# A gated linear recurrence and two feed-forward layers on one core: one list for the whole order of work

### Which function is being tuned?

```python
mag = np.sqrt(a_re * a_re + a_im * a_im)
scale = np.minimum(mag, 0.999) / (mag + 1e-06)
a_re_n, a_im_n = (a_re * scale, a_im * scale)
for t in range(S):
    new_re = ar * S_re - ai * S_im
    new_im = ar * S_im + ai * S_re
    S_re, S_im = (new_re + kv, new_im)
    y[:, :, t] = np.einsum('bhd,bhde->bhe', q[:, :, t], S_re)
# MoE 1: (silu(x @ w_gate) * (x @ w_val)) @ w_out      384 -> 1536 -> 384
# MoE 2: maximum of x @ w1, x @ w2, x @ w3, @ w_out    384 -> 768 -> 384
```

### Which lines change?

The two functions that gave the order of a slot, and the loops over slots on each engine, are replaced by one list, `order`, for the whole kernel, written out without a hardware loop. In it the phases of the second slot (`d1` on) stand at the start of the first slot, their squares and `d0` ahead of it; the phases of the third slot are begun in the middle of the first slot (`a0`, `d0`, `a1`) and ended at the start of the second; the second slot's phases and products use temporaries of their own, in `h1`. The phases of the fourth slot stand 4.2 places behind the start of the third slot, behind its first fills. Later slots have their phases and factors where the running value of `turned` or the start of the slot puts them. ScalarE loads no activation table ahead of `a1` and `a2` in early places; it also builds the masks, which GpSimd built before. VectorE makes the rotations of the fourth slot too.

```diff
-def plan(moe, lag=0.0):
-    att += [(6.2, "d6"), (4.6, "bp"), (13.4, "pre"), (13.8, "c0"), (15.4, "c1"), (17.0, "c2"),
-            (22.0, "a0"), (22.6, "d0"), (22.65, "d1"), (23.0, "a1"), (24.1, "d2"), (24.2, "d3"), (24.3, "unit"),
-            (25.1, "a2"), (25.5, "d4"), (26.3, "d5")]
-def early_slot(p):
-    att += [(37.5, "a0"), (38.7, "d0"), (38.71, "d1"), (38.8, "a1"), (39.8, "d2"), (39.81, "d3"), (39.82, "unit"),
-            (39.83, "a2"), (39.84, "d4"), (39.85, "d5")]
+def phases(first):
+    steps = ((0.0, "a0"), (0.6, "d0"), (0.65, "d1"), (1.0, "a1"), (2.1, "d2"), (2.2, "d3"), (2.3, "unit"), (3.1, "a2"),
+             (3.5, "d4"), (4.3, "d5"))
+    return [(first + at, a) for at, a in steps]
+def factors(local, on_dve):
+    steps = [(local, "bp"), (local + 8.8, "pre"), (local + 9.2, "c0"), (local + 10.8, "c1"), (local + 12.4, "c2")]
+    return steps + ([(local + 12.45, "rk"), (local + 12.5, "rq")] if on_dve else [])
+def order(lag=0.0):
+    for p in range(EARLY):
+        put(p, early_attention(-40.0 * (EARLY - p)))
+        put(p, [(-40.0 * (EARLY - p) + at, a) for at, a in
+                ((0.1, "d1"), (0.2, "d2"), (0.3, "d3"), (0.4, "unit"), (2.5, "a2"), (2.6, "d4"), (2.7, "d5"))])
+    put(1, [(-60.0, "a0"), (-47.0, "d0"), (-46.9, "a1")])
+    start, turned = 0.0, 0.0
+    for p in range(EARLY, TOTAL):
+        shift = max(0.0, turned - start)
+        put(p, [(start + shift + at, a) for at, a in attention()])
+        length = sum(parts(f) for f in MOE_FILLS[p % QUADS])
+        if p + 1 < TOTAL:
+            first = max(turned + (4.2 if p == EARLY else 2.0), start - sum(parts(f) for f in MOE_FILLS[(p + 1) % QUADS]) + 22.0)
+            put(p, phases(first))
+            local = max(first + 10.6, start + shift + 4.6)
+            put(p, [(max(first + 5.1, start + shift + 6.2), "d6"), *factors(local, p + 1 <= LAST_ROTATED_BY_DVE)])
+            turned = local + (14.0 if p + 1 <= LAST_ROTATED_BY_DVE else 16.2)
+        start += length
...
+            build_masks()
+            for place, a in ((-1, "bp"), (-1, "pre"), (0, "a1")):
+                step(0, place, a)
+            for kind, p, a in order():
+                if kind == "att":
+                    step(0, p, a)
+                else:
+                    moe_fill(0, p, *a)
...
                 elif a == "a1":
-                    nc.scalar.preload_act_table_set("natural_log_exp_and_others")
+                    if p >= EARLY:
+                        nc.scalar.preload_act_table_set("natural_log_exp_and_others")
...
+            for p in range(1, TOTAL):
+                local_products(p)
+                if p > LAST_SCANNED_BY_DVE:
+                    scans(p)
+                if p > LAST_ROTATED_BY_DVE:
+                    turns(p)
```

More of the change, by code:

```diff
@@ L80, with score_steps @@
 LAG = 1.15
-N_DVE, N_DVE_PHASE, N_TURN, N_CHAIN = (12, 11), 10, 38, 23
+N_DVE = (12, 11)
 N_LEVELS, N_MK = 7, 6
-AHEAD = ("a0", "d0", "d1", "a1", "d2", "d3", "unit", "a2", "d4", "d5")
+TOTAL = B * SLOTS
+MOE_FILLS = [list(range(0, 25)), list(range(25, FILLS))]
+LAST_SCANNED_BY_DVE, LAST_ROTATED_BY_DVE = 2, 3
 def parts(f):
     return K1 // KM if F_O1 <= f < F_W else K2 // KM if f >= F_O2 else 1
-def score_steps(start, every, head):
-    at = [start + every * i for i in range(STEPS)] + [start + every * (STEPS - 1) + 1.0]
+def score_steps(start, every, head, scale=1.0):
+    at = [start + every * i for i in range(STEPS)] + [start + every * (STEPS - 1) + scale]
@@ L135, in early_slot @@
-def early_slot(p):
[L140 to L146, removed]
-    att += [(37.5, "a0"), (38.7, "d0"), (38.71, "d1"), (38.8, "a1"), (39.8, "d2"), (39.81, "d3"), (39.82, "unit"),
-            (39.83, "a2"), (39.84, "d4"), (39.85, "d5")]
-    for _, a in sorted(att, key=lambda x: x[0]):
-        yield p + (a in AHEAD), a
+    steps += [(at[i - 1] + (0.35 if i > 6 else -0.4) * scale, ("L", i)) for i in range(2, STEPS + 1)]
@@ new lines, in score_steps, with early_attention @@
+    steps += [(at[i - 1] + 0.3 * scale, ("Q", i)) for i in range(1, STEPS + 1)]
+    steps += [(at[i] + 0.9 * scale, ("D", i)) for i in range(STEPS)]
+    steps += [(at[i] - 0.05 * scale, ("B", i)) for i in range(1, 7)]
+    steps += [(at[5] + scale, "X")]
+    return steps
+def early_attention(start):
+    steps = [(0.5 + 1.2 * i, ("T", i)) for i in range(TURNS)]
+    steps += [(4.0, "M"), (4.1, "W"), (6.9, ("B", 0)), *score_steps(9.5, 3.4, 5.1, 3.4)]
+    steps += [(37.2, ("K", 0)), (37.3, ("K", 1)), (37.4, ("K", 2)), (38.5, "U"), (39.5, ("Y", 0)), (39.6, ("Y", 1))]
+    steps += [(5.2, "d6"), (17.75, "bp"), (18.55, "norm"), *((20 + 1.7 * i, ("scan", 2 ** i)) for i in range(6))]
+    steps += [(36.0, "pre"), (37.3, "c0"), (37.31, "c1"), (37.32, "c2"), (38.6, "rk"), (38.7, "rq")]
+    return [(start + at, a) for at, a in steps]
@@ new lines, in attention @@
+def attention():
+    steps = [(0.2, ("T", 0)), (0.6, ("T", 1)), (1.4, ("T", 2)), (2.2, ("T", 3)), (3.0, ("T", 4)), (3.8, ("T", 5))]
+    steps += [(2.6, "M"), (2.65, "W"), (5.0, ("B", 0)), *score_steps(5.5, 1.9, 3.0)]
+    return steps + [(21.2, ("K", 0)), (21.5, ("K", 1)), (21.9, ("K", 2)), (23.2, "U"), (24.9, ("Y", 0)), (25.5, ("Y", 1))]
+def phases(first):
+    steps = ((0.0, "a0"), (0.6, "d0"), (0.65, "d1"), (1.0, "a1"), (2.1, "d2"), (2.2, "d3"), (2.3, "unit"), (3.1, "a2"),
+             (3.5, "d4"), (4.3, "d5"))
+    return [(first + at, a) for at, a in steps]
@@ new lines, in factors, with put @@
+def factors(local, on_dve):
+    steps = [(local, "bp"), (local + 8.8, "pre"), (local + 9.2, "c0"), (local + 10.8, "c1"), (local + 12.4, "c2")]
+    return steps + ([(local + 12.45, "rk"), (local + 12.5, "rq")] if on_dve else [])
+def order(lag=0.0):
+    steps = []
+    def put(p, items):
+        steps.extend((at, ("att", p, a)) for at, a in items)
+    for p in range(EARLY):
[15 more added lines that the diff above has]
+        start += length
+    start = 0.0
+    for p in range(EARLY, TOTAL + QUADS):
+        for f in MOE_FILLS[p % QUADS]:
+            for i in range(parts(f)):
+                late = min(lag, 0.3) if F_O2 - 2 <= f < F_O2 or f == F_W - 1 else lag
+                steps.append((start + 0.5 + (late if i == parts(f) - 1 else 0), ("moe", p // QUADS - 1, (f, i))))
+                start += 1.0
+    return [x for _, x in sorted(steps, key=lambda x: x[0])]
@@ L241, in quad_of @@
             return p % QUADS
-        def has(b, p, a):
-            norm = isinstance(a, str) and a not in ("M", "W", "X", "U")
-            return not (isinstance(b, int) and norm and p + (a in AHEAD) + 1 >= SLOTS)
         def is_early(b, p):
-            return isinstance(b, int) and b == 0 and p < EARLY
+            return p < EARLY
         def second(b, p):
-            return is_early(b, p) and p == 1
+            return p == 1
         def planes_of(b, p):
@@ L265, in wait, with phase_value, on_dve_value, tmp_of @@
                 eng.wait_ge(s, value)
-        def ended(b, p, i):
-            return isinstance(b, int) and b == B - 1 and (p, i) > (SLOTS - 1, TR_PRE)
+        turn_order = [(p, {"bp": TR_BP, "pre": TR_PRE}.get(a) if isinstance(a, str) else
+                       {"T": 0, "K": TR_K, "Y": TR_Y}[a[0]] + a[1])
+                      for kind, p, a in order() if kind == "att" and (a in ("bp", "pre") or a[0] in ("T", "K", "Y"))]
+        turn_at = {(-1, TR_BP): 0, (-1, TR_PRE): 1, **{x: i + 2 for i, x in enumerate(turn_order)}}
         def tr_at(p, i):
-            return (p * TR_SLOT + i) % 2 if p >= 0 else i - TR_BP
+            return turn_at[p, i] % 2
         def tr_value(b, p, i):
-            if p < 0:
-                return 1
-            return b * (SLOTS * TR_SLOT // 2) + ((p * TR_SLOT + i + 2 - 2 * ended(b, p, i)) // 2 + 1)
+            return turn_at[p, i] // 2 + 1
+        def phase_value(b, p, n, i):
+            return i if p <= 1 else (p - 1) * n + i
+        def on_dve_value(b, p):
+            return 1 if p == 0 else p + 1
+        def tmp_of(b, p):
+            return tmp_early if second(b, p) else tmp
         def sc_value(b, p, i):
@@ L294, in last_y @@
         def last_y(eng, b, p):
-            if isinstance(b, int) and b == 0 and p == 0:
+            if p == 0:
                 return
@@ L406, in load_a @@
             def load_a(b, p):
-                rotated = max(p - 1, 0) if isinstance(b, int) and b == 0 and p <= EARLY else per_slot(b, p, 1, 0)
+                rotated = max(p - 1, 0) if p <= EARLY else per_slot(b, p, 1, 0)
                 for plane, src in enumerate((a_re, a_im)):
@@ L511, in step @@
                 if a == "bp":
-                    pe.wait_ge(local_ready, per_slot(b, p + 1, 1, 1))
+                    pe.wait_ge(local_ready[second(b, p + 1)], phase_value(b, p + 1, 1, 1))
                     wait(pe, tr_drained[tr_at(p, TR_BP)], tr_value(b, p, TR_BP) - 1)
@@ L631, in step @@
                     last.then_inc(tr_filled[tr_at(p, f)], 1)
[L633 to L638, removed]
             pe.wait_ge(eye, 1)
@@ L643, in _ @@
```

(134 more changed lines are left out.)

172 lines of the change are left out of this document (62 added, 110 removed).

### What does the profiler show before the change?

How to read it: one execution, slowest core, us unless ns; L and a number is a source line. 1 busy time by engine, 2 the same in 40 slices (tenths; PEclk the granted TensorE clock), 3 DMA queues, 4 the chain that set the end, 5 groups by cost and what they waited for, 6 DMA issues and landing times.

```text
span 1390.4 us, 30742 instructions
## 1 busy us (share of the span) xinstructions
PE 1254.2 (90%) x12128; PEld 793.7 (57%) x12128; DVE 836.4 (60%) x1221; ACT 547.8 (39%) x1136; POOL 544.8 (39%) x720
## 2 busy tenths in 40 slices
PE   0477689999999989999999989999999999999998
PEld 0366556665565556665565556665565556665555
DVE  7788767673958557673958547673858556341101
ACT  2534444545363344545353344534353343421100
POOL 3404082733646443733645443643645443000000
PEclk9996789999999999999999999999999999999999
DMA  3940101010010201010010201010010100000000
GB/s 84 238 139 19 42 12 41 13 36 27 2 43 3 64 8 40 14 36 26 2 43 3 59 13 40 15 36 26 2 43 3 49 13 1 10 2 18 0 0 17
DMA packets 55549, 44.59 MB, mean 32 GB/s; under 512 B 39904, under 2 KB 45280, under 8 KB 55392
## 3 DMA queue, kind: packets, MB, share of 16 engines
q1 hardware_dynamic: 51936, 37.76, 10.8%
q10 hardware_dynamic: 3456, 4.72, 0.9%
HBM read 37.75 MB, written 7.08 MB: 32 GB/s over the span
## 4 chain that ended last, share of the span: by engine, by line
PE 62%; POOL 14%; issue 10%; DVE 8%; ACT 3%; POOLq 1%; DMA 1%; DVEq 0%; SPq 0%; ACTq 0%
PE mo L493 17%; PE mo L479 16%; PE mo L486 14%; POOL chain_tmp L350 4%; POOL bp_tmp L374 3%; PE mo L500 3%; POOL un L351 3%; PE sc L571 2%; PE mo L508 2%; POOL bp L378 2%; PE sc L577 2%; POOL bp L377 2%; PE sc L600 1%; PE tr L590 1%; PE tr L537 1%
## 5 line engine op out<-in xcount | busy, mean ns | idle before, releaser
L493 PE MATMUL mo<-x2T,w_sb 128*128 128x384 f32 x864 | 298.2, 494 | 4.7 <-ACT x2T L675 4.7
L493 PEld LDWEIGHTS mo<-x2T,w_sb 128*128 128x128 f32 x864 | 157.8, 190 | 106.8 <-ACT x2T L675 7.1
L479 PE MATMUL mo<-xT,wv_sb 128*128 128x384 f32 x576 | 209.9, 501 | 0.0
L479 PE MATMUL mo<-xT,wg_sb 128*128 128x384 f32 x576 | 203.7, 490 | 0.0
L486 PE MATMUL mo<-h,wo_sb 128*128 128x384 f32 x576 | 198.5, 490 | 0.0
L479 PEld LDWEIGHTS mo<-xT,wg_sb 128*128 128x128 f32 x576 | 108.2, 192 | 69.9 <-issue 1.8
L486 PEld LDWEIGHTS mo<-h,wo_sb 128*128 128x128 f32 x576 | 105.0, 190 | 63.5 <-issue 1.4
L903 DVE TENSOR_TENSOR QT<-QT,MB 96x768 f32<-96x768 f32 x96 | 113.6, 1183 | 43.4 <-PE sc L571 25.2
L479 PEld LDWEIGHTS mo<-xT,wv_sb 128*128 128x128 f32 x576 | 103.4, 191 | 57.3 <-issue 1.2
L893 DVE TENSOR_TENSOR KT<-KT,MB 96x768 f32<-96x768 f32 x96 | 130.5, 1360 | 4.6 <-DVE h L862 4.5
L775 ACT COPY MK<-KT 96x768 f32<-96x768 f32 x80 | 73.7, 921 | 134.2 <-DVE KT L893 131.6
(11 more groups left out here) (133 smaller groups left out, 1844.4 us busy)
## 6 DMA issues: line engine op xcount, KB each, us to landing
kn<-in_k_dram SPq DMA_DIRECT2D x16, 288.0 KB, 4.5
qn<-in_q_dram SPq DMA_DIRECT2D x16, 288.0 KB, 4.5
out_dram<-x2T ACTq DMA_DIRECT2D x24, 192.0 KB, 1.9
un<-in_a_re_dram SPq DMA_DIRECT2D x15, 288.0 KB, 3.2
un<-in_a_im_dram SPq DMA_DIRECT2D x15, 288.0 KB, 3.3
w_sb<-in_moe_w_dram SPq DMA_DIRECT2D x3, 1152.0 KB, 15.9
v_turned<-in_v_dram SPq DMA_DIRECT2D x8, 288.0 KB
wo_sb<-in_moe_w_out_dram SPq DMA_DIRECT2D x1, 2304.0 KB, 21.2
```

Source lines behind the costliest of these rows:

```text
L479: last = nc.tensor.matmul(mo[bank][:, 0:TOK], w[:, c, g * P:(g + 1) * P], xT[:, c, :], start=c == 0, stop=c == KM - 1)
L493: last = nc.tensor.matmul(mo[bank][:, 0:TOK], w3_sb[i][:, c, g * P:(g + 1) * P], x2T[:, c, :], start=c == 0, stop=c == KM - 1)
```

### What were the times without the change?

| what | value |
|---|---|
| time, median of 3 runs | 1391.12 us (1391.02 to 1392.93) |
| profiled execution: its own time / its span | 1392.18 us / 1390.4 us |
| PE (TensorE matmul) busy | 1254.2 us (90%) |
| DVE (VectorE) busy | 836.4 us (60%) |
| ACT (ScalarE) busy | 547.8 us (39%) |
| POOL (GpSimd) busy | 544.8 us (39%) |
| mean granted clock of TensorE | 0.977 |

### Did it help?

New time over old: 1.0223, so slower.

The changed kernel takes 1422.45 us (median of 4 runs, 1419.87 to 1425.59) against 1391.27 us for the kernel before (median of 4 runs): a ratio of 1.0223, 95% interval 1.0200 to 1.0245. It is 31 us slower. Ratios, here and in the experiments, are taken between executions made side by side, of which one of the kernel before, in a slow state at 2608.62 us, is left out. The profiled execution of the kernel after is the slowest of its four, so differences between profiles come out some 2 us larger than those between medians.

A forecast was written before the change was run, and what follows sets the result against it. TensorE was taken to wait on coming slots' factors until about 190 us and to be nearly always busy afterwards. Gains of 14, 2, 5, 3, 1 and 1 us sum to 26 us, giving 1365 us, range 1352 to 1379.

The forecast's parts named there:

- Behind 190 us I expect almost nothing.: After about 190 us TensorE is nearly always busy with fills and attention, its matmuls unchanged, so almost no gain.
- Between the second and the third slot: 14 us, and 2 us from the clock.: Phases behind the first fills close TensorE waits of 9.0 and 5.1 us; perhaps 2 us more from time at half clock.
- the second slot's products: In the second slot the earlier start of the products gives about 1 us.
- The earlier phases of the first and second slot: 5 us, 3 us and 1 us.: Between first and second slot 5 us; ahead of the first, fewer phase steps and no table loads 3; second slot's products 1.
- The loop written out: 1 us.: In the second slot, the loop that is written out gives about 1 us.
- The strongest way to the other side: TensorE waits for the fourth slot's products; 14 later slots inherit 2 us each, about 1393 us; chance of slower 0.04.

### Why was the prediction wrong?

The forecast was 1365 us, 26 us faster; measured were 1422.45 us, 31 us slower. The main cause is the place of the phases and factors in the later slots. Because the fourth slot's phases were set behind the first fills of the third slot, everything that follows from them in the list stood late too, up to 9.6 places (a place is one part of a feed-forward fill), and worked that off by only 1.2 places a slot. With the places of the kernel before put back from there on, and all else of the change kept, the kernel took 1394.67 us: 27.8 of the 31.2 us. The twelve slots from the fourth to the fifteenth took 931.5 us instead of 969.2. The other 3.4 us are a net: the first two slots lost some 10 us by the rest of the change, and the list written out won some 7.6 us behind them.

**"Behind 190 us I expect almost nothing."** This is the step that failed. It argued from totals: TensorE is nearly always busy there, and its matmuls do not change. But TensorE was busy for 96% of those slots because the other engines' work on the next slot stood where it held nothing up. The formula moved that work to where the transposed tiles are copied and the scores begin, and GpSimd's products behind it. Over slots 4 to 15 TensorE waited 10.4 us for the products (not at all before), 11.6 us ahead of the first score step (3.5 before), and 16.3 us where 11.0 had been for the copies. In the fifth slot the 24 copies took 19.9 us instead of 12.8 with the old places, and the transposes waited 5.2 us for them instead of 0.9. Over slots 4 to 15 idle time of TensorE rose from 38.4 to 55.8 us. The diff held the warning: the running value `turned` sets the next slot's phases, so that a delay in the third slot is inherited. Of the loss of 30.1 us in these slots 22.7 stand in the first three of them, where the phases are 6.4 to 9.6 places late. But two later slots, where the lateness is down to 0.8 places, are still 4.3 and 4.4 us longer: so not all of it is a delay that works itself off.

**The clock.** The same matmuls were busy for 913.4 us in those slots against 900.7 before and 898.3 with the old places. The granted clock was 0.94 in the fourth and fifth slots, 1.00 before. A fall after a long wait can be seen in the third slot, where TensorE stood for 5.2 us: in the windows of 5 us the granted clock is 1.00 while TensorE is busy 2.53 us from 190 to 195, and 0.78 in the next. Between its two levels, 1.2 and 2.4 GHz, 0.78 is a stretch that was partly at the lower one. So 17.4 us more of waits went with 12.7 us more of busy time, 30 us together. The Trainium skill, TensorE: Matmul & The Clock Gate, Part 1, says that a gate halves the array's clock after the engine has been idle; the 0.50 from 160 to 175 us in the kernel before, where it had been busy for 0.96 us of the first 10, agrees.

**"Between the second and the third slot: 14 us, and 2 us from the clock."** The wait of 9.0 us did go, and the one of 5.1 us for the products too. But the phases, set behind the first fills, now stood in the third slot on the same queues as its copies and its VectorE products; TensorE waited 5.2 and 2.8 us ahead of score steps instead, and the third slot took 86.2 us where it had taken 81.5. With the phases put back the wait was there again (9.1 us; the third slot began 11.1 us later), and the third slot took 81.6 us. From the start of the second slot to that of the fourth the change won 1.8 us (144.2 against 146.0), where 14 and 2 were forecast, and 1 for the second slot's products.

**"The earlier phases of the first and second slot: 5 us, 3 us and 1 us."** Ahead of the first slot nothing was won: its first transpose began at 41.1 us instead of 40.5. It waits for VectorE's rotation, and VectorE's steps up to the unit phases ended at the same time with the table loads (15.05 us) as without them (15.11), while two steps for the second slot's phases now stood ahead of the rotation (35.15 us instead of 34.54). The wait of 3.82 us between the slots went, but the first slot got longer, 68.7 us against 64.2. Its new step `a0`, the squares for the third slot, came to ScalarE before its input: ScalarE stood for 13.68 us until the load had landed at 83.7 us, and a copy behind it held a score step for 6.0 us. With that one step 12 places later the kernel took 1415.81 us, 6.6 us less, of which 3.8 us are seen in the first slot. In each of the first two slots there was also a wait of about 4.5 us for GpSimd's products, 0.3 us at most before: in the first slot TensorE came there 5.8 us sooner and the products ended only 1.4 us sooner. In the second the products, which were to start earlier, began later (at 115.6 us, 5.7 us after the slot's first transpose, against 4.8 before), since the unit phases still stand behind the rotations on VectorE.

**"The loop written out: 1 us."** With the old places the kernel that is written out took 931.5 us for slots 4 to 15, the one with loops 939.1. So this term was too small: of the 7.6 us, 6.5 stand in the seventh and eleventh slots, which open a round of the old loop, and where ScalarE stood for 3.62 and 3.37 us with no releaser before its first copy. No run took the loop alone, but in these slots the two kernels have the same number of ScalarE and VectorE instructions (843 and 827).

**The strongest way to the other side** was named: later slots inherit the delay, 2 us each in 14 slots, 1393 us. The direction was right, and the size was 30.1 us in 12 slots and 4.7 us in the third. The wait that was to start it, for the fourth slot's products, did not occur; the third slot's waits were ahead of its scores, and then came waits for copies, scores and the products of later slots. It got a chance of 4% with no place of the list worked out. Writing down the places for four slots, by the formula in the diff, would have shown them.

**Table loads.** They are not more in number than before (38 against 40; 34 with the old places), but some fell between copies. With them taken away from the later phases the changed kernel took 1404.51 us, 17.9 us less; the same at the old places gave 10.1 us. So about 8 of the 27.8 us come from where the loads stood, the four additional ones included.

What stays open: how the remaining 20 us divide between ScalarE's own operations, VectorE's waits for them and the late products; no run parted these. Nor was it tried whether the gain ahead of the third slot can be had with the later slots at their old places: with the fourth slot's phases 4 places sooner than in the change the wait ahead of the third slot stayed away (it began at 169.1 us) and the kernel took 1410.56 us, but the formula still set the slots behind.

### What carries over to other kernels?

When a list of places is made by a formula with a running value, work out the places of the next few slots before and after, and look at what each engine does there; the cost of a step is the urgent work that stands behind it in the same queue. A delay is only cheap if the slack per round is large against it: here up to 9.6 places late, with 1.2 places of slack a slot, cost 30.1 us in the next twelve slots, 22.7 of them in the first three. That a bottleneck engine is busy for 0.96 of a stretch shows that its suppliers are well placed there, not that they can be moved.

### What did the runs show of the hardware?

Each table load took 1.28 us, and in the fifth slot of the kernel after the operation behind it began 0.01 us after its end (348.75 + 1.28 = 350.03, start at 350.04); the one before it had ended at 348.65. The Trainium skill, ScalarE: Activation LUTs, What ACT_TABLE_LOAD costs, gives 1283 ns for the load, which agrees, and a drain of some 1380 ns besides, 2.66 us for each switch. No such drain is to be seen here: from the end of one operation to the start of the next there are 1.39 us.

GpSimd's products took longer in the changed kernel, at the same shapes and number. Groups of instructions, POOL (busy, mean ns of one, idle before), after:

```profile
L380 POOL TENSOR_TENSOR chain_tmp<-un 128x192 f32<-128x192 f32 x154 | 118.0, 766 | 12.1
L381 POOL TENSOR_TENSOR un<-chain_tmp 128x96 f32<-128x96 f32 x154 | 87.5, 568 | 12.1
```

with the old places:

```profile
L381 POOL TENSOR_TENSOR chain_tmp<-un 128x192 f32<-128x192 f32 x154 | 103.4, 671 | 12.1
L382 POOL TENSOR_TENSOR un<-chain_tmp 128x96 f32<-128x96 f32 x154 | 74.8, 486 | 12.1
```

With the phases and factors at the old places the means are 671 instead of 766 ns and 486 instead of 568; with the phases 4 places sooner they are 727 and 531. In the late places other work of VectorE stands beside them; what slows them was not tested.
